# Attention with a delta rule, then two expert layers: w1 in larger transfers, chunk steps in halves, four preparation banks

## Chip, cores and metric

The kernel runs on one core of a Trainium2 chip. The metric is the device time of one execution in microseconds. Six names are used for the engines: PE (TensorE), DVE (VectorE), ACT (ScalarE), POOL (GpSimd), SP (SyncE, which only issues transfers here) and the DMA queues.

## What is computed

Three layers follow one another on float32 data. The first is a gated linear attention with a delta rule, for 4 x 8 heads of 768 steps and 48 features; the second routes 3072 tokens of 384 features to 8 experts by shares that are balanced in 8 rounds; the third is a bilinear layer.

```python
def _attn_ref(q, k, v, beta):
    k_n = k / (np.linalg.norm(k, axis=-1, keepdims=True) + 1e-06)
    for t in range(S):
        y[:, :, t] = einsum('bhd,bhde->bhe', q[:, :, t], state)
        v_old = einsum('bhde,bhd->bhe', state, kt)
        state = state + bt * einsum('bhd,bhe->bhde', kt, vt - v_old)

def _moe_ref(x, w_gate, w1, w2):
    P = exp(x @ w_gate - max)
    for _ in range(8):
        P /= P.sum(1) + 1e-09; P /= P.sum(0) + 1e-09; P *= N / E
    for e in range(E):
        out += P[:, e:e + 1] * (np.maximum(x @ w1[e], 0.0) @ w2[e])

def _moe2_ref(x, w1, w2, w3, w_out):
    return ((x @ w1) * (x @ w2) @ w3) @ w_out
```

## The kernel before

**Three parts.** `attention` (lines 57 to 791) is one block of instructions, written out without loops; `route` (826 to 1072) and `bilinear` (1075 to 1241) share a second block, with hardware loops. All orders between engines are written by hand as semaphore waits. Every engine works through its own list in order, so an instruction that waits holds back all behind it.

**Attention.** The 768 steps are cut in chunks of 64 (CHUNK), two chunks make a group, six groups are the six bodies g = 0 to 5 of `loop` (207). 32 heads are 16 pairs; a pair is two heads in the two halves of the 128 partitions. Before the loop and in each body TensorE prepares later groups: `keys` (transposes of k, then `grams`) and `queries` (transposes of q, then `products`), through the preparation banks `prep_bank`, two PSUM banks used in turn and emptied by ScalarE (`copy_turned`, `copy_wide`). VectorE inverts 32 x 32 blocks for the next group in `invert` (514), a chain of 31 steps j; between its steps, in fixed slots (`between`, 554), it does its parts of the present group: SUBTRACT0, UPDATE0, SUBTRACT1 and the norms. `compose` (685) puts the blocks together to the inverse of a chunk.

**A chunk** is four steps on TensorE (748 to 775): residual (state times keys, VectorE subtracts it from v), write (inverse times residual, ScalarE copies it as `delta`, 445), output (state times queries plus gates times delta, ScalarE copies it as `y`, 442) and update (keys times delta, VectorE adds it to `state`, 552). Each step is done in QUADS = 4 parts of four pairs, one PSUM bank each. Behind the update, `turn_x` transposes y for the experts, `take_x` (388) copies it to `x_raw`, and GpSimd's `split_x` (283) makes a high and a low part of x.

**Fillers.** `fold` (198) cuts the product of v3 and v_out, needed only by the last layer, into 80 units (16 groups of transposes and 64 products); `fill` puts them between TensorE's steps, spread evenly over the 39 steps of bodies 0 to 2, and `take` lets ScalarE copy their results at the same places.

**The first expert's weights** are loaded into `w_raw` in the last body (234 to 241), rearranged by `feature_rows` (49) since features lie in another order on the partitions than in memory: six transfers of 64 partitions for each block of 128 columns of w1. ScalarE casts them (452 to 456) into the high parts, GpSimd's `split_w` (294) makes the low parts.

**Experts.** For each expert e and tile of 512 tokens, `make(f)` is nine matmuls for block f of the hidden layer, `use(f)` nine matmuls of the second product, two blocks later. `hidden` (931) on ScalarE and `low_part` (957) on VectorE make the two parts of the hidden layer. `scale` (963) multiplies a finished tile by the shares in `p_wide`, and GpSimd's `add` (901) adds it to `acc`. In an expert's last tile the next expert's weights are cast and split as soon as the old block is used (943 to 953, `split1`, `split2`); SP loads them into four stage buffers (`load`, 852). Before the experts' first tiles are finished, the balancing of the shares (`sinkhorn`, 977) runs on VectorE and GpSimd between the low parts; the shares go to memory and come back spread over all partitions (872 to 879, `load_shares`).

## Time and profile before

| | us |
|---|---|
| median of 3 runs | 2368.37 |
| lowest, highest | 2368.09, 2372.1 |
| the profiled execution | 2368.53 |
| its span, first to last instruction | 2366.8 |
| TensorE busy | 2234.5 (94%) |
| VectorE, ScalarE, GpSimd busy | 676.2, 521.6, 502.4 |
| mean granted TensorE clock | 0.955 |

The span is divided by the parts of the program: attention ends at about 443 us, the experts at about 2039 us, and the bilinear layer takes the rest. The granted clock is given as a share of full speed (1.00 is 2.4 GHz, 0.50 is 1.2 GHz); a mean between the two says how much of a stretch was spent at each. In a timeline a row gives the start, the duration, the engine, the line, the operation with its operands and how many equal ones it merges; square brackets show how long the engine was idle before it and what released it. "issue" there means that nothing in the profile released it.

### The profile page before, as it was taken

How to read it: one execution, taken by the hardware profiler on the slowest of the kernel's cores; microseconds unless marked ns; L12 is line 12 of the kernel's file. 1: busy time of each engine (PE TensorE's matmuls, PEld its weight loads, DVE VectorE, ACT ScalarE, POOL GpSimd, SP SyncE). 2: the span in 40 equal slices, each digit the busy share in tenths (PEclk: the TensorE clock that was granted, in tenths of full speed). 3: DMA queues.
4: the chain of work that ended last, by engine and by line, in shares of the span. 5: the costliest groups of instructions: out<-in, count | busy, mean ns of one | idle time of the engine just before them, and what ended most of it. 6: DMA issues, size and time to landing. Idle time of an engine off the chain costs nothing.

```text
span 2366.8 us, 42637 instructions
## 1 busy us (share of the span) xinstructions
PE 2234.5 (94%) x16734; PEld 1870.3 (79%) x16734; DVE 676.2 (29%) x1264; ACT 521.6 (22%) x965; POOL 502.4 (21%) x419
## 2 busy tenths in 40 slices
PE   4899888688999999999999999999999999999996
PEld 4777778577888888888888888888888888788885
DVE  6764554332222222222222222222222222311111
ACT  2333333211121121121112112112112211322221
POOL 1221122401230131131122103113012210522321
PEclk7898877798999999999999999999999999999998
DMA  9443412010020020011001002001100100100000
GB/s 150 74 73 58 63 29 68 2 41 10 8 64 4 9 60 11 9 30 36 9 12 59 9 5 62 9 9 36 31 9 18 53 9 4 53 14 13 13 19 21
DMA packets 181889, 74.95 MB, mean 32 GB/s; under 512 B 129576, under 2 KB 174632, under 8 KB 181800
## 3 DMA queue, kind: packets, MB, share of 16 engines
q1 hardware_dynamic: 179784, 68.91, 13.0%
q10 hardware_dynamic: 2016, 4.72, 0.6%
q8 instruction: 72, 1.18, 0.2%
q14 instruction: 17, 0.14, 0.0%
HBM read 67.22 MB, written 6.39 MB: 31 GB/s over the span
## 4 chain that ended last, share of the span: by engine, by line
PE 77%; DVE 1%; issue 1%; SPq 1%; DMA 0%; POOL 0%; ACT 0%; DVEq 0%; ACTq 0%; POOLq 0%
PE mbank L1047 33%; PE mbank L1061 32%; PE mbank L1218 8%; PE mbank L1233 4%; SPq L855 1%; DVE sums L985 0%; DVE x_lo L1180 0%; DMA p_wide<-p_rows 0%; POOL acc L905 0%; DMA stage<-v3o 0%; DVE scaled L969 0%; DVE h_lo L960 0%; DVE x_hi L1183 0%; SPq L857 0%; DMA p_rows<-by_token 0%
## 5 line engine op out<-in xcount | busy, mean ns | idle before, releaser
L1047 PE MATMUL mbank<-x_hi,weights 128*128 x2304 | 713.7, 391 | 25.1 <-DVE h_lo L960 23.7
L1061 PE MATMUL mbank<-h_hi,weights 128*128 128x512 f32 x2304 | 709.8, 389 | 0.0
L960 DVE SCALAR_TENSOR_TENSOR h_lo<-mbank,h_hi 128x512 fp32r<-128x512 f32 x384 | 265.5, 692 | 961.1 <-ACT h_hi L934 961.0
L1047 PEld LDWEIGHTS mbank<-x_hi,weights 128*128 128x128 f32 x2304 | 434.6, 189 | 116.7 <-issue 26.4
L934 ACT ACTIVATE h_hi<-mbank 128x512 fp32r<-128x512 f32 x384 | 229.6, 598 | 1255.2 <-PE mbank L1047 1255.2
L1061 PEld LDWEIGHTS mbank<-h_hi,weights 128*128 128x128 f32 x2304 | 433.1, 188 | 90.0
L1047 PE MATMUL mbank<-x_lo,weights 128*128 x1152 | 450.2, 391 | 0.0
L1061 PE MATMUL mbank<-h_lo,weights 128*128 128x512 f32 x1152 | 448.3, 389 | 0.0
L905 POOL TENSOR_TENSOR acc<-acc,scaled 128x512 f32 (+1 forms) x144 | 182.3, 1295 | 1122.7 <-DVE scaled L969 1083.4
L1047 PEld LDWEIGHTS mbank<-x_lo,weights 128*128 128x128 f32 x1152 | 217.5, 189 | 45.3
L1061 PEld LDWEIGHTS mbank<-h_lo,weights 128*128 128x128 f32 x1152 | 216.5, 188 | 44.9
L1218 PE MATMUL mbank<-x_lo,weights 128*128 128x512 f32 x864 | 205.5, 393 | 5.2 <-DVE x_lo L1180 3.5
L1218 PEld LDWEIGHTS mbank<-x_lo,weights 128*128 128x128 f32 x864 | 162.1, 189 | 39.7 <-DVE x_lo L1180 5.4
L969 DVE TENSOR_TENSOR scaled<-mbank,p_wide 128x512 f32<-128x512 f32 x144 | 90.8, 685 | 249.2 <-PE mbank L1061 227.7
L1127 POOL TENSOR_TENSOR h_lo<-scaled,h_hi 128x512 fp32r<-128x512 f32 x48 | 62.0, 1292 | 208.3 <-ACT h_hi L1152 208.3
L1233 PE MATMUL mbank<-x_hi,h_hi 128*128 128x384 f32 x384 | 98.0, 336 | 0.0
L1191 DVE TENSOR_TENSOR scaled<-mbank,p_wide 128x512 f32<-128x512 f32 x48 | 33.2, 692 | 215.7 <-PE mbank L1218 212.8
L909 POOL TENSOR_TENSOR weights<-stage,weights 128x384 fp32r<-128x384 f32 x64 | 64.6, 1015 | 117.7 <-ACT weights L948 117.7
L1233 PEld LDWEIGHTS mbank<-x_hi,h_hi 128*128 128x128 f32 x384 | 70.3, 188 | 2.8
L532 DVE TENSOR_TENSOR d_prob<-d_prob,prod 128x31 f32<-128x31 f32 (+15 forms) x186 | 71.8, 386 | 2.3
L527 DVE TENSOR_TENSOR prod<-l_prob,d_prob 128x31 f32<-128x31 f32 (+15 forms) x186 | 68.5, 368 | 6.4
L1233 PE MATMUL mbank<-x_hi,h_lo 128*128 128x384 f32 x192 | 64.6, 337 | 0.0
(129 smaller groups left out, 1483.8 us busy)
## 6 DMA issues: line engine op xcount, KB each, us to landing
stage<-in_moe_w_dram SPq DMA_DIRECT2D x72, 192.0 KB, 2.4
p_wide<-p_rows SPq DMA_DIRECT2D x48, 256.0 KB, 3.2
stage<-in_moe_w_dram SPq DMA_DIRECT2D x336, 32.0 KB
k_pad<-in_k_dram SPq DMA_DIRECT2D x12, 384.0 KB, 6.8
k_rows<-in_k_dram SPq DMA_DIRECT2D x24, 192.0 KB, 5.2
q_pad<-in_q_dram SPq DMA_DIRECT2D x12, 384.0 KB, 7.0
v_raw<-in_v_dram SPq DMA_DIRECT2D x24, 192.0 KB, 4.3
out_dram<-stage SPq DMA_DIRECT2D x24, 192.0 KB
```

The lines of the kernel that those rows point to most:

```text
L527: ins = dve.tensor_tensor(part, l_prob[:, j + 1:, j].unsqueeze(2).to_broadcast(shape), d_prob[:, j, 0:j + 1].unsqueeze(1).to_broadcast(sha ...
L532: step(dve.tensor_tensor(grown, grown, part, ALU.add), 2 * j + 3)
L905: pool.tensor_tensor(tile, tile, scaled[:, k], ALU.add).then_inc(added, 1)
L909: pool.tensor_tensor(w1_lo[:, f], stage1[:, f % RING], w1_hi[:, f].bitcast(F32), ALU.subtract).then_inc(low1, 1)
L934: act.activation(h_hi[:, f % RING], banks[f % 2][:], ACT.Relu).then_inc(high_h, 1)
L960: dve.scalar_tensor_tensor(h_lo[:, f % RING], banks[f % 2][:], 0.0, h_hi[:, f % RING].bitcast(F32), ALU.max, ALU.subtract).then_inc(low_h, 1)
L969: dve.tensor_tensor(scaled[:, k], banks[2 + K * s + k][:], p_wide[:, s], ALU.mult).then_inc(scaled_ready, 1)
L1047: mm = pe.matmul(banks[f % 2][:], w[:, f, rows], x[:, tile], start=first, stop=(k == K - 1 and x is x_lo))
L1061: mm = pe.matmul(banks[2 + K * s + k][:], w[:, f, cols], h[:, f % RING], start=(f == 0 and w is w2_hi and h is h_hi), stop=(f == FC - 1 an ...
L1127: pool.tensor_tensor(h_lo[:, f % RING], ab_sb[:, f % 2], h_hi[:, f % RING].bitcast(F32), ALU.subtract).then_inc(ab_low, 1)
L1218: mm = pe.matmul(bank[:], w[:, f, rows], z[:, s, k], start=first, stop=(k == K - 1 and z is z_lo))
L1233: mm = pe.matmul(banks[4 + u][:, 0:DM], h[:, f % RING, cols], w[:, f], start=(f == 0 and h is h_hi and w is u_hi), stop=(f == FC - 1 and h ...
```

## The change

- The steps of a chunk are done in two halves of eight pairs (QUADS = 2), one bank each, so VectorE's slots are two instead of four for each step, and ScalarE's copies of delta are twice as wide. The four banks that the halves leave are used so: two become preparation banks, of which there are now four. The grams and products wait for the transposes of the half of the pairs that they read.
- The fold units are spread over steps 4 to 43 instead of 0 to 39.
- w1 is held by feature block (k) first, so its rearranged transfers have rows of 512 or 1024 columns instead of 128. The first expert's w1 is loaded in six transfers in body 4 and w2 in body 5; both are cast and split in seven pieces, spread over body 5 on ScalarE. At the start the gate weights are loaded last.
- In the expert part w1 comes in halves of four blocks, six transfers each; the first half for expert 1 is issued ahead of the wait for the shares. Expert 0 writes its scaled tiles to `acc` instead of adding to it; the clear of `acc` is gone.

```diff
-QUADS = B
+QUADS = 2
...
-SUBTRACT0 = (4, 5, 6, 7)
-UPDATE0 = (14, 15, 16, 17)
-SUBTRACT1 = (18, 19, 20, 21)
+SUBTRACT0 = (4, 6)
+UPDATE0 = (14, 16)
+SUBTRACT1 = (18, 20)
...
-        prep_bank, v3_bank, v3o_bank = banks[4:6], banks[6], banks[7]
+        prep_bank, v3_bank, v3o_bank = banks[2:6], banks[6], banks[7]
...
+        w1_raw = w_raw[:, 0].rearrange("q (k m) -> q k m", k=K)
+        PIECES = [(0, slice(k * F, (k + 1) * F)) for k in range(K)] + [(1, slice(i * 2 * DM, (i + 1) * 2 * DM)) for i in range(4)]
...
-        FOLD_STEPS = sum(STEPS[:FOLD_BODIES])
+        FOLD_FROM, FOLD_STEPS = 4, sum(STEPS[:FOLD_BODIES]) + 4
         FOLDS = 2 * FC + FC * FC
 
         def folds(g, step):
-            at = min(sum(STEPS[:g]) + step, FOLD_STEPS)
-            return range(FOLDS * at // FOLD_STEPS, FOLDS * min(at + 1, FOLD_STEPS) // FOLD_STEPS)
+            at = sum(STEPS[:g]) + step - FOLD_FROM
+            first, end = (min(max(i, 0), FOLD_STEPS - FOLD_FROM) for i in (at, at + 1))
+            return range(FOLDS * first // (FOLD_STEPS - FOLD_FROM), FOLDS * end // (FOLD_STEPS - FOLD_FROM))
...
+                if nxt and not nxt2:
+                    sp.wait_ge(made, at_t(g) + COMPOSE)
+                    for k, rows, src in feature_rows(w1[0]):
+                        sp.dma_start(w1_raw[rows, k], src).then_inc(w1_loaded, 16)
                 if not nxt:
-                    sp.wait_ge(upd_done, TURNS * g)
                     sp.wait_ge(made, at_q(g) + TURN)
                     sp.wait_ge(inv_ready, 2 * g + 2)
-                    for f in range(FC):
-                        for k, rows, src in feature_rows(w1[0][:, f * 128:(f + 1) * 128]):
-                            sp.dma_start(w_raw[rows, 0, f, k * 128:(k + 1) * 128], src).then_inc(w_loaded, 16)
-                    sp.dma_start(w_raw[:, 1], w2[0].rearrange("(f p) n -> p f n", p=128)).then_inc(w_loaded, 16)
+                    sp.dma_start(w_raw[:, 1].rearrange("q (f n) -> q f n", f=FC), w2[0].rearrange("(f p) n -> p f n", p=128)
+                                 ).then_inc(w2_loaded, 16)
...
+            sp.dma_start(v_out_sb[:], v_out.rearrange("(m p) n -> p m n", p=128)).then_inc(vo_loaded, 16)
+            load_k(2)
             for k, rows, src in feature_rows(w_gate):
                 sp.dma_start(gate_raw[rows, k], src).then_inc(gate_loaded, 16)
-            sp.dma_start(v_out_sb[:], v_out.rearrange("(m p) n -> p m n", p=128)).then_inc(vo_loaded, 16)
-            load_k(2)
...
+                m, part = PIECES[i]
                 pool.wait_ge(w_high, i + 1)
-                pool.tensor_tensor(w_lo[:, m, fs], w_raw[:, m, fs], w_hi[:, m, fs].bitcast(F32), ALU.subtract).then_inc(w_low, 1)
+                pool.tensor_tensor(w_flat[:, 2 + m, part], w_raw[:, m, part], w_flat[:, m, part].bitcast(F32), ALU.subtract
+                                   ).then_inc(w_low, 1)
...
                 if nxt:
+                    split_x(g, 0)
                     values(g + 1, 1 - par)
                 else:
-                    for i in range(FC):
+                    for i in range(2):
+                        split_w(i)
+                    split_x(g, 0)
+                    for i in range(2, len(PIECES)):
                         split_w(i)
                     split_x(g, 1)
...
+            def high_w(g, pieces):
+                if g < GROUPS - 1:
+                    return
+                for i in pieces:
+                    m, part = PIECES[i]
+                    act.wait_ge(w2_loaded if m else w1_loaded, 16 if m else 32 * PARTS)
+                    act.copy(w_flat[:, m, part], w_raw[:, m, part]).then_inc(w_high, 1)
...
+                high_w(g, (0,))
...
-                                act.copy(y[:, b].rearrange("q i (j d) -> q j i d", j=QP),
-                                         src.rearrange("q (j i d) -> q j i d", j=QP, i=PARTS)).then_inc(ready, 1)
+                                for i in range(B // QUADS):
+                                    one = src[:, i * PARTS * HALF:(i + 1) * PARTS * HALF]
+                                    ins = act.copy(y[:, b * (B // QUADS) + i].rearrange("q i (j d) -> q j i d", d=D // PARTS),
+                                                   one.rearrange("q (j i d) -> q j i d", i=PARTS, d=D // PARTS))
+                                ins.then_inc(ready, 1)
...
+                        high_w(g, (((1,), (2,)), ((4,), (5, 6)))[c][out is y])
...
-                    if c == 0 and not nxt:
-                        act.wait_ge(w_loaded, 16 * (2 * PARTS * FC + 1))
-                        for i in range(FC):
-                            m, fs = i % 2, slice(i // 2 * 2, i // 2 * 2 + 2)
-                            act.copy(w_hi[:, m, fs], w_raw[:, m, fs]).then_inc(w_high, 1)
+                    high_w(g, (3,) if c == 0 else ())
...
-                if at + n >= 2:
-                    pe.wait_ge(copied, at + n - 1)
-                return prep_bank[(at + n) % 2]
+                if at + n >= 4:
+                    pe.wait_ge(copied, at + n - 3)
+                return prep_bank[(at + n) % 4]
...
-                pe.wait_ge(copied, at_k(g) + TURN)
                 for j in range(WIDE):
+                    pe.wait_ge(copied, at_k(g) + TURN // 2 * (j % 2 + 1))
                     grams(at_k(g), j, par)
...
+                    if n >= 2:
+                        pe.wait_ge(copied, at_t(g) + n - 1)
...
+        w1_hi, w1_lo = (weights[:, i].rearrange("q f n -> q (f n)").rearrange("q (k f m) -> q k f m", k=K, f=FC) for i in (0, 2))
+        w2_hi, w2_lo = weights[:, 1], weights[:, 3]
+        stage1 = sb("stage1", [128, K, RING, 128])
...
+        def load(e, half):
+            sp.wait_ge(low1, FC * e + RING * half + RING + FC)
+            cols = slice(half * RING * 128, (half + 1) * RING * 128)
+            for k, rows, src in feature_rows(w1[e + 1][:, cols]):
+                sp.dma_start(stage1[rows, k].rearrange("q f m -> q (f m)"), src).then_inc(st1_loaded, 16)
+            for s in range(RING):
+                load_rest(FC * e + RING * half + s, s, w2_in[e + 1, RING * half + s])
+
+        def load_last(half):
+            sp.wait_ge(low1, FC * (E - 1) + RING * half + RING + FC)
+            cols = slice(half * RING * 128, (half + 1) * RING * 128)
+            sp.dma_start(stage1[:].rearrange("q k f m -> q k (f m)"), v1[:, cols].rearrange("(k p) m -> p k m", p=128)
+                         ).then_inc(st1_loaded, 32 * PARTS)
+            for s in range(RING):
+                load_rest(FC * (E - 1) + RING * half + s, s, v2_in[RING * half + s])
...
+        load(0, 0)
         sp.wait_ge(turned, 1)
         for a in range(4):
             sp.dma_start(p_out[a], by_token[a * 32:(a + 1) * 32].rearrange("q (b i) -> q b i", i=32)).then_inc(p_stored, 16)
         sp.wait_ge(p_stored, 64)
-        with sp.Fori(0, E - 1) as e:
-            for f in range(RING):
-                load(FC * e + f, f, e + 1, f)
+        with sp.Fori(0, E - 2) as e:
             load_shares(e)
-            for f in range(RING, FC):
-                load(FC * e + f, f - RING, e + 1, f)
-        for f in range(RING):
-            load_last(FC * (E - 1) + f, f, f)
+            load(e, 1)
+            load(e + 1, 0)
+        load_shares(E - 2)
+        load(E - 2, 1)
+        load_last(0)
         load_shares(E - 1)
-        for f in range(RING, FC):
-            load_last(FC * (E - 1) + f, f - RING, f)
+        load_last(1)
...
-        pool.memset(acc, 0.0).then_inc(acc_zero, 1)
-        pool.wait_ge(acc_zero, 1)
...
+        def first(n):
+            pool.wait_ge(scaled_ready, 3 * n + K + 4)
+            pool.sem_inc(added, K)
...
+        with pool.Fori(0, TILES - 1) as g:
+            first(g)
+        splits(0)
+        first(TILES - 1)
+        with pool.Fori(1, E) as e:
+            pool.wait_ge(added, 3 * TILES * e + 3)
+            pool.sem_inc(waited, 1)
+            with pool.Fori(0, TILES - 1) as g:
+                add(TILES * e + g, g)
+            splits(e)
...
-                    act.wait_ge(st1_loaded[f % RING], 64 * PARTS * e + 32 * PARTS * (f // RING) + 32 * PARTS)
-                    act.copy(w1_hi[:, f], stage1[:, f % RING]).then_inc(high1, 1)
+                    act.wait_ge(st1_loaded, 64 * PARTS * e + 32 * PARTS * (f // RING) + 32 * PARTS)
+                    act.copy(w1_hi[:, :, f], stage1[:, :, f % RING]).then_inc(high1, 1)
...
+        def scale_first(g2, s):
+            n = 2 * g2 + s
+            dve.wait_ge(p_loaded[s], 16 * g2 + 16)
+            dve.wait_ge(g2_done, FC * n + FC + RING)
+            for k in range(K):
+                dve.tensor_tensor(ac[:, k, bass.ds(n * T, T)], banks[2 + K * s + k][:], p_wide[:, s], ALU.mult
+                                  ).then_inc(scaled_ready, 1)
```

## Rows read from the trace of the kernel before

**Rows 1.** Stretches: us, busy us of each engine, PE clock, DMA share, GB/s.

```profile
300.00:360.00 60.00, 51.41 (x1361) 46.40 (x1358) 35.06 (x93) 23.77 (x48) 14.06 (x9) 0.80 0.19 29
...
560.00:600.00 40.00, 40.00 (x178) 33.13 (x177) 8.28 (x13) 5.98 (x10) 3.79 (x3) 1.00 0.02 7
```

**Rows 2.** Waits of TensorE from 443 us: total, times, longest (us).

```profile
PE mbank L1047 <- DVE h_lo L960: 23.7, 3, 17.4
```

**Rows 3.** Chain that ended last, in order of time: start us, us, what.

```profile
451.42 5.49 DVE sums L985
...
460.59 4.19 PE mbank L1047 x9
...
503.66 0.59 SPq L855
...
524.46 3.60 DMA p_wide<-p_rows
...
541.34 4.20 PE mbank L1047 x9
545.55 2.61 PE mbank L1061 x9
548.15 2.05 PE mbank L1047 x9
```

**Rows 4.** Timeline of GpSimd, first wait of the experts.

```profile
449.01 7.86 POOL L894 MEMSET acc<- 128x9216 f32 x1
```

**Rows 5.** Timeline of TensorE, end of attention; in brackets idle before, releaser.

```profile
422.69 0.45 PE L743 MATMUL bank<-state,q_turned 48*64 48x48 f32 x4 [10.41 <-ACT delta L445]
...
433.28 0.95 PE L712 MATMUL bank<-ident,y 64*64 64x64 f32 x16
437.57 0.76 PE L722 MATMUL bank<-x_hi,gate_hi 128*128 128x512 f32 x1 [3.33 <-POOL x_lo L291]
```

**Rows 6.** Timelines of SP, ScalarE and GpSimd, end of attention.

```profile
380.72 27.48 SPq L240 DMA_DIRECT2D w_raw<-in_moe_w_dram  x48
...
416.37 5.96 ACT L456 CAST weights<-w_raw 128x768 fp32r<-128x768 f32 x8 [7.74 <-DMA w_raw<-in_moe_w_dram]
...
409.32 1.81 POOL L291 TENSOR_TENSOR x_lo<-x_raw,x_hi 128x768 fp32r<-128x768 f32 x1
417.27 14.17 POOL L297 TENSOR_TENSOR weights<-w_raw,weights 128x768 fp32r<-128x768 f32 x8 [6.14 <-ACT weights L456]
```

**Rows 7.** Timeline of TensorE in three preparation steps.

```profile
179.90 1.15 PE L610 MATMUL bank<-ident,q_pad 128*128 128x128 f32 x8 [0.24 <-ACT q_turned L343]
...
199.03 0.43 PE L621 MATMUL bank<-k_turned 48*32 48x64 f32 x6 [4.49 <-issue]
...
328.69 2.10 PE L621 MATMUL bank<-k_turned 48*32 48x64 f32 x133 [0.68 <-ACT k_turned L343]
```

**Rows 8.** Timelines of TensorE, SP, ScalarE and VectorE around the first body.

```profile
64.05 1.11 PE L643 MATMUL bank<-ident,v_sb 128*128 128x128 f32 x4 [12.05 <-ACT v_turned L372]
...
46.51 3.59 SPq L261 DMA_DIRECT2D gate_raw<-in_moe_w_gate_dram  x6
...
58.00 4.65 SPq L216 DMA_DIRECT2D b_raw<-in_beta_dram  x4
...
61.34 2.19 ACT L416 ACTIVATE t_turned<-d_turned,in_block 128x1024 f32<-128x1024 f32 x2 [8.37 <-DVE d_turned L536]
...
72.38 0.35 DVE L546 TENSOR_TENSOR delta<-v_raw,bank 128x192 f32<-128x192 f32 x1
```

**Rows 9.** Timelines of TensorE and ScalarE in the fifth body.

```profile
363.25 4.14 PE L743 MATMUL bank<-delta,t_turned 64*64 64x48 f32 x64 [1.73 <-DVE delta L546]
...
346.08 0.32 ACT L445 COPY delta<-bank 128x192 f32<-128x192 f32 x1 [1.19 <-PE bank L743]
```

**Rows 10.** Timelines of SP and ScalarE in the last tile of an expert.

```profile
847.82 4.29 SPq L855 DMA_DIRECT2D stage<-in_moe_w_dram  x6
...
853.85 0.51 ACT L948 CAST weights<-stage 128x384 fp32r<-128x384 f32 x1 [1.09 <-DMA stage<-in_moe_w_dram]
```

More of the change, by code:

```diff
@@ L839, in route @@
     ordered, turned, p_stored = sem("ordered"), sem("turned"), sem("p_stored")
-    acc_zero = sem("acc_zero")
     waited = sem("waited")
-    st1_loaded = [sem(f"st1_loaded{i}") for i in range(RING)]
+    st1_loaded = sem("st1_loaded")
     st2_loaded = [sem(f"st2_loaded{i}") for i in range(RING)]
```

77 lines of the change are left out of this document (32 added, 45 removed).

## The prediction

> **What bounds the kernel now.** I read the table of stretches first, then TensorE's waits, then the chain that ended last, then the timelines at the places where TensorE stands still. The reader should see three regimes. In the attention part (up to 443 us) TensorE is the busiest engine, but its clock changes between its two levels: in a typical 60 us it was busy 51.41 us at a mean granted clock of 0.80 [rows 1]. From 560 us on it is busy without a gap at 1.00 [rows 1], one group of nine matmuls after another at 2.05 us each [rows 3]; nothing but less matmul work can shorten that, and the change removes no matmul. Between the two lies the stretch from 405 to 550 us, and there the time is lost: before the expert matmuls TensorE waited 23.7 us in three pieces, the longest 17.4 [rows 2], and before that 10.41 and 3.33 us at the end of attention [rows 5]. So the edits are to be priced at those waits, and at the clock that fell after them.
>
> **The end of attention.** The load of the first expert's weights is issued as 49 transfers that hold the SP queue for 27.48 us from 380.72 [rows 6]. ScalarE waits for them, then makes all eight casts in one piece, 416.37 to 422.33 [rows 6], and only then copies the residual that TensorE needs: idle from 412.28 to 422.69 [rows 5]. Then TensorE runs the rest of the chunk at half clock, from 422.69 to 434.23, waits 3.33 us for the last split of x, and starts the logits at 437.57 [rows 5]. The change loads w1 with six transfers one body earlier and w2 as one early transfer, and cuts the casts into seven pieces, each placed behind the copies that TensorE waits for. Nothing is left of the 10.41 us. What is late next is GpSimd: it does the same 14.17 us of weight splits [rows 6], in a fixed order. Its split of the first half of x ended at 411.13 (409.32 + 1.81); pieces 0 and 1 now run before that, so five remain (one of 1024 columns, four of 768; 14.17/8 = 1.77 us per 768, so 2.36 + 4 x 1.77 = 9.4). They end at about 420.6; the second split of x, some 2.7 us, ends at 423.3. TensorE itself, free to go on from about 413, needs 11.5 us for what stood between 422.69 and 434.23 if its clock stays low, about 6.5 if it stays at full level: done between 419.5 and 424.5, x split by 423 to 428. The clock was at its full level when the idle stretch began, so I take 423.4 for the logits: 14.2 earlier. The logits and what follows took 5.1 us partly at half clock and should take 3.8. Gain **15.5** (bounds 10 and 17).
>
> **The start of the experts, first wait.** Tensor_scalar L985, an operation on 24 columns, took 5.49 us [rows 3], while GpSimd's clear of the accumulator ran from 449.01 for 7.86 us [rows 4]; both end at 456.9. TensorE then idled 4.97 us of the 23.7 and took 4.19 us for its next nine matmuls instead of 2.05 [rows 3]. The change drops the clear, because expert 0 now writes the accumulator instead of adding to it. Gain 4.97 + 2.2 = **7.2**. A rule stands behind that row: the Trainium skill, SBUF — State Buffer, "Who interferes with whom", says that a tensor_scalar that enters a two-port mode and a GpSimd instruction exclude each other for the whole instruction. By that rule the operation becomes short; if it were slow for a reason of its own, the 7.2 would be nought.
>
> **Second wait.** SP issues the weights of the next expert ahead of the routing shares: the batch starts at 503.66, and the shares are transferred at 524.46 in 3.60 us [rows 3]. Then come the scaling and GpSimd's first additions, and TensorE resumes at 541.34 after 17.4 us [rows 2, 3]; its next two groups take 4.20 and 2.61 us where 2.05 is the pace [rows 3], 2.7 lost. With the change that batch is issued at the start of the block, before SP waits for the routing, so the shares start about 20 us earlier, and with the clear gone the whole routing is another 7 us earlier. They then land some 8 us before VectorE can use them, since VectorE first has to finish its low parts of the second tile. TensorE needs tile 0's banks only two groups of nine after tile 1, and the scaling (three operations) is done by then, with no GpSimd addition between. What is late next is nothing: it is the order of the later tiles, which show no wait. Gain 17.4 + 2.7 = **20.1** (bounds 12 and 20.1).
>
> **A price.** The expert part now starts after two idle stretches of about 4 us with logits between. The low clock may reach into its first groups further than before; one slow group of nine costs 2.1 us. I put 1.5 (0 to 4) against the gain.
>
> **Four preparation banks.** Before, TensorE waited 0.24 us in each batch of transposes, as at 179.90, and 0.68 between transposes and products where no fold lies between, as at 328.69 [rows 7]. There are six waits of the first kind in bodies 0 to 2, and in bodies 3 and 4 two waits of 0.24 or 0.16 and three of about 0.68: 3.9 us in all. Against that stand idle pieces of TensorE that nothing in the trace releases, 4.49 us at 199.03 among them [rows 7]; they come inside the densest run of small matmuls, four such runs. If they come from the supply of instructions, being early only makes them longer. So between 0 and 3.9; I take **2.5**. The same edit shortens the start by perhaps **0.5**.
>
> **Halves of eight pairs.** The matmuls are the same. ScalarE's residual copies were 0.32 us for 192 columns [rows 9] and become one of about 0.58; VectorE's 0.35 [rows 8] become 0.6. TensorE spends about 1 us on half a step at full clock, 1.8 at half clock, so the copy of one half is hidden behind the matmuls of the other, with 0.2 us to spare at full clock. That cover is thin: without it each hand-over would cost up to 0.6. VectorE takes its parts in fixed slots between the steps of the inversion, and at 363.25 TensorE waited 1.73 us for one [rows 9]; the first half is ready about 0.6 later than the first quarter was, the last half 0.5 to 1 earlier than the last quarter. I put 0 (5 lost to 3 won over ten such steps).
>
> **Folds four steps later, gate weights later.** In body 0 TensorE stood still until 64.05, the last 12.05 us because a fold's turn stood in its queue ahead of the recurrence [rows 8]. Now it does the first step before that and can start composing at 63.2. But the six gate transfers (3.59 us of issue) move behind the four b_raw transfers, which end at 62.65 [rows 8] with the gate ahead of them; so the gate's own issue now ends there and it lands near 65. ScalarE and VectorE both have to pass it before body 0, which they entered at 61.34 and about 63 [rows 8]: 2.5 to 4 us later. VectorE's first residual slot, 72.38 [rows 8], goes to about 75, with the second two inversion steps behind. TensorE then starts the output step about 5 us earlier than now, but owes the eight folds of those steps, about 5 us at full clock, and may do the output step at half clock (3.7 more). Two to three us come back in body 3, where the folds now cover waits. Taken as **0** (4 lost to 4 won).
>
> **The sum.** 15.5 + 7.2 + 20.1 - 1.5 + 2.5 + 0.5 = 44.3. The profiled execution took 2368.53 us (span 2366.8), the median was 2368.37, so both give the same: 2368.4 - 44.3 = **2324**.
>
> **The experts' weight batches.** They go from rolling single blocks to halves of four. In the last tile of an expert, the second half can be issued only when the fourth block is split, about 846; six transfers took 4.29 us to issue [rows 10], so the last lands near 853 to 854, where ScalarE waits for it in front of the next hidden activation at 852.2. Today's wait there is of the same kind, 1.09 us at 853.85 [rows 10], and TensorE shows none. The activation is needed by a group that starts at about 858.3, so there are 4 us of cover. The price is nought.
>
> **Rivals.**
> (a) Late halves. If six transfers of 64 partitions take more than about 6 us after the last issue, TensorE waits in each of eight changes of weights; at 8 us it is 2 us each, 16 in all: 2340. The Trainium skill, DMA: Bandwidth & Descriptors, "Rules for kernel authors", says that transfers to disjoint partition halves serialize, which speaks for this rival. Against it speaks that the pieces are longer, 2 KB a row instead of 512 B, and that the same bytes come through now. Chance 0.05.
> (b) The shares or the routing stay late, since they have another limit than SP's batch: half of the 20.1 is not had, 2335. Or L985 is slow by itself, 2331. Together 0.08.
> (c) The tail gives only 5 to 10, because the weight pieces on ScalarE or GpSimd's backlog meet a low clock: 2331. Chance 0.12.
> (d) Body 0 with the late gate and the supply of instructions take more than assumed: 2331. Chance 0.15.
> (e) The attention part gains more, because fewer gaps keep the clock at its full level. A mean clock of 0.80 means two fifths of the time at the low level [rows 1]; 12 us less is possible: 2313. Chance 0.12.
> (f) Slower than before: the hand-overs of halves. Of 12 chunks with four hand-overs, all would cost 0.6 us, 29 us, and these gaps hold the clock at its lower level for 25 us more: 2378. It decides at 44 us lost, so nearly every hand-over must be uncovered; for it speaks that the spare is 0.2 us, against it that one half's matmuls hide the other's copy. Chance 0.02.
>
> **How the numbers follow.** The forecast, 2324, has 0.46; its own range is 2318 to 2330. The range over the cases takes in (a) to (e) apart from their far ends: 2311 to 2338. Within 0.2% (4.7 us, about what a measurement of this kernel can tell from no change) is only a mixture of (c), (d) and (f): 0.01. Slower is (f): 0.02. Faster: 0.97.
>
> **What would show it.** Right: the 10.41 us wait for L445 gone and the logits near 423; L985 at a fraction of a us; no TensorE wait over 2 us between the expert start and 550; the shares transferred before 500; the experts' pace of 2.05 us unchanged from there to the end. Wrong: a wait for st1_loaded that reaches TensorE at each change of weights; waits for the ScalarE copies of halves in every step; the attention part longer than before minus the tail; a mean clock in the attention part below 0.8.

## The result, and the profile after

| | before | after |
|---|---|---|
| median (runs) | 2369.15 us (4) | 2345.33 us (4) |
| lowest, highest | 2368.09, 2372.1 | 2343.81, 2352.19 |
| profiled execution, its span | 2368.53, 2366.8 | 2345.07, 2343.3 |

The ratio is 0.9903, interval 0.9882 to 0.9925. The change is faster, as forecast, but by 23.5 us in the profiled executions where 44.3 were forecast, and 2345 lies outside the range of 2311 to 2338.

Stages of the span, cut at the same work of TensorE in both kernels (us). The experts end where the bilinear layer's first wait begins:

| | first logits of group 4 | of group 5 | first expert matmul | experts | bilinear |
|---|---|---|---|---|---|
| before | 398.5 | 437.6 | 443.9 | 1597.5 | 325.4 |
| after | 398.9 | 425.2 | 431.9 | 1585.7 | 325.6 |

So 12.0 us came from ahead of the experts (18.5 forecast), 11.8 from the experts (25.8 forecast).

The stretches that answer to [rows 1] (us, busy us of PE, PEld, DVE, ACT, POOL, PE clock, DMA share, GB/s):

```profile
300.00:360.00 60.00, 53.27 (x1409) 50.21 (x1411) 39.03 (x87) 22.42 (x46) 15.38 (x10) 0.74 0.25 54
560.00:600.00 40.00, 40.00 (x178) 33.11 (x177) 8.80 (x13) 5.98 (x10) 0.00 (x0) 1.00 0.02 7
```

The steady pace of the experts is unchanged. The attention part is as long as before up to its tail, at a lower granted clock in this stretch. TensorE's waits from the first expert matmul on, to set beside [rows 2]:

```profile
PE mbank L1091 <- DVE h_lo L995: 12.3, 8, 3.9
PE mbank L1091 <- DVEq L1044: 1.4, 1, 1.4
```

The 1.4 us stand ahead of the first expert matmul, as in the kernel before. Of the 23.7 us in three waits the longest, 17.4, is gone, and eight waits of 12.3 us in all are left. One, 3.9 us, lies at the start; the chain there, beside [rows 3]:

```profile
431.57 7.77 issue
439.34 0.39 POOL sums L919
...
441.85 4.20 PE mbank L1091 x9
446.05 2.48 PE mbank L1105 x9
448.53 2.04 PE mbank L1091 x9
```

What this wait goes back to is not VectorE's h_lo but GpSimd's first reduction over the partitions: it starts 7.40 us after the first expert matmul (431.94). In the kernel before it started 4.84 us after it (443.91):

```profile
448.75 0.38 POOL L893 PARTITION_ALL_REDUCE sums<-sums  x1 [11.33 <-issue]
```

Then the first group takes 4.20 us, as in [rows 3].

The other seven waits, 0.8 to 1.5 us each and 8.4 in all, lie at the seven changes from one expert's weights to the next. The eighth change, to the bilinear layer, has one plain transfer in place of the six, and no wait. The chain at the second change:

```profile
812.55 1.03 POOL weights L937
813.60 0.07 SPq L881
...
817.53 6.92 DMA stage<-in_moe_w_dram
...
825.30 0.60 ACT h_hi L969
825.93 0.70 DVE h_lo L995
826.63 0.04 issue
826.68 2.34 PE mbank L1091 x9
```

SP issues the second half of w1 as soon as the fourth block is split, the last of its six transfers lands 6.92 us after SP began to issue it, ScalarE's cast of it stands ahead of the hidden activation, and TensorE waits for the low part of that activation. The group behind the wait takes 2.34 us. The same place at the first change, on SP and on ScalarE:

```profile
616.90 4.26 SPq L881 DMA_DIRECT2D stage<-in_moe_w_dram  x6
```

```profile
627.38 0.51 ACT L983 CAST weights<-stage 128x384 fp32r<-128x384 f32 x1 [8.89 <-DMA stage<-in_moe_w_dram]
627.80 0.51 ACT L988 CAST weights<-stage 128x384 fp32r<-128x384 f32 x1
628.21 0.59 ACT L969 ACTIVATE h_hi<-mbank 128x512 fp32r<-128x512 f32 x1
```

ScalarE stood 8.89 us, against 1.09 in [rows 10], and went on 6.2 us after the end of the issue (621.16). In [rows 10] it went on 1.7 us after it (852.11 to 853.85). Those six transfers had the same arrangement of rows, but 32 KB each; these have 128 KB.

The end of attention, beside [rows 5] and [rows 6], on TensorE and then GpSimd:

```profile
425.21 0.77 PE L741 MATMUL bank<-x_hi,gate_hi 128*128 128x512 f32 x1 [5.01 <-POOL x_lo L295]
```

```profile
412.66 5.91 POOL L301 TENSOR_TENSOR weights<-w_raw,weights 128x1024 fp32r<-128x1024 f32 x3
418.84 3.58 POOL L301 TENSOR_TENSOR weights<-w_raw,weights 128x768 fp32r<-128x768 f32 x2 [0.27 <-ACT weights L423]
422.36 0.82 POOL L293 CAST x_hi<-x_raw 128x768 fp32r<-128x768 f32 x1
423.26 1.80 POOL L295 TENSOR_TENSOR x_lo<-x_raw,x_hi 128x768 fp32r<-128x768 f32 x1
```

The 10.41 us wait is gone. GpSimd now works with hardly a gap from the first split of x to the second, and TensorE waits 5.01 us for it.

### The profile page after: what moved, and what is told of

Read it like the earlier page. It is cut to its first block, busy times and chain, and to the rows that moved or that the text cites. A ratio compares the mean times of both kernels' runs of the same rounds, so it can differ in the third digit from the quotient of the medians.

```text
span 2343.3 us, 41609 instructions
## 1 busy us (share of the span) xinstructions
PE 2225.7 (95%) x16734; PEld 1865.2 (80%) x16734; DVE 673.8 (29%) x1216; ACT 512.7 (22%) x940; POOL 473.0 (20%) x399
## 4 chain that ended last, share of the span: by engine, by line
PE 77%; DMA 2%; issue 1%; SPq 1%; DVE 0%; ACT 0%; POOL 0%; ACTq 0%; DVEq 0%; POOLq 0%
PE mbank L1091 32%; PE mbank L1105 32%; PE mbank L1262 9%; PE mbank L1277 4%; DMA stage<-in_moe_w_dram 2%; SPq L881 1%; DVE h_lo L995 0%; POOL weights L937 0%; ACT h_hi L969 0%; ACT weights L983 0%; DVE x_lo L1224 0%; DVE stage L1240 0%; DVE scaled L1012 0%; DVEq L840 0%; DVE scaled L1235 0%
## 5 line engine op out<-in xcount | busy, mean ns | idle before, releaser
L1091 PE MATMUL mbank<-x_hi,weights 128*128 x2304 | 712.7, 391 | 13.8 <-DVE h_lo L995 12.3
L933 POOL TENSOR_TENSOR acc<-acc,scaled 128x512 f32 (+1 forms) x126 | 160.2, 1299 | 1009.2 <-DVE scaled L1012 1009.2
L1012 DVE TENSOR_TENSOR scaled<-mbank,p_wide 128x512 f32<-128x512 f32 x126 | 79.3, 685 | 205.8 <-PE mbank L1105 205.8
L937 POOL TENSOR_TENSOR weights<-stage,weights 128x384 fp32r<-128x384 f32 x64 | 64.6, 1015 | 237.7 <-issue 129.8
L1235 DVE TENSOR_TENSOR scaled<-mbank,p_wide 128x512 f32<-128x512 f32 x48 | 33.2, 692 | 215.7 <-PE mbank L1262 214.4
L942 POOL TENSOR_TENSOR weights<-stage,weights 128x384 fp32r<-128x384 f32 x64 | 64.2, 1013 | 8.3 <-ACT weights L988 8.3
```

The source lines that it names most:

```text
L933: pool.tensor_tensor(tile, tile, scaled[:, k], ALU.add).then_inc(added, 1)
L937: pool.tensor_tensor(w1_lo[:, :, f], stage1[:, :, f % RING], w1_hi[:, :, f].bitcast(F32), ALU.subtract).then_inc(low1, 1)
L942: pool.tensor_tensor(w2_lo[:, f], stage2[:, f % RING], w2_hi[:, f].bitcast(F32), ALU.subtract).then_inc(low2, 1)
L1012: dve.tensor_tensor(scaled[:, k], banks[2 + K * s + k][:], p_wide[:, s], ALU.mult).then_inc(scaled_ready, 1)
L1091: mm = pe.matmul(banks[f % 2][:], w[:, k, f], x[:, tile], start=first, stop=(k == K - 1 and x is x_lo))
```

## The experiments

A profiled span lies about 1.8 us below the time of its execution.

### The seven waits at the changes of weights

**Activation ahead of the cast.** The cast of block f is moved behind the next hidden activation:

```diff
                 if f < FC:
                     hidden(n, f)
-                    act.wait_ge(st1_loaded, 64 * PARTS * e + 32 * PARTS * (f // RING) + 32 * PARTS)
-                    act.copy(w1_hi[:, :, f], stage1[:, :, f % RING]).then_inc(high1, 1)
+                for a in (f,) if f < RING else (f - 1,) if RING < f <= FC else ():
+                    act.wait_ge(st1_loaded, 64 * PARTS * e + 32 * PARTS * (a // RING) + 32 * PARTS)
+                    act.copy(w1_hi[:, :, a], stage1[:, :, a % RING]).then_inc(high1, 1)
```

> The changed kernel, but in an expert's last tile ScalarE takes the next hidden activation ahead of the cast that waits for the second half of w1 (casts of blocks 4 to 7 stand one step later). Theory A (the seven TensorE waits of 0.82 to 1.53 us, 8.43 us in all, come from ScalarE standing in front of that transfer): all seven are gone, the expert part from its first matmul to the bilinear part's first wait is 1577.3 us or a little less instead of 1585.7, the kernel about 2336. Theory B (the waits come from something else at the change of weights, such as GpSimd's splits): the seven waits stay, 2345.

2337.97 us (2335.93 to 2339.4), ratio 0.9873 [0.9855, 0.9891]. The expert part is 1574.5 us, 11.2 less than after: 8.4 of waits, and some 2 us from the groups behind them, which took 2.34 us at a pace of 2.04. All seven waits are gone, though ScalarE still waits for the transfer up to 5.9 us. What is left is the wait at the start:

```profile
PE mbank L1092 <- DVE h_lo L996: 4.0, 1, 4.0
```

**Where the transfer's time comes from.** The same six transfers with the source as plain neighbouring rows, and then one transfer for all. Both runs leave the features of w1 in the wrong order, so their results are wrong and they only price the transfers:

```diff
-            for k, rows, src in feature_rows(w1[e + 1][:, cols]):
+            for k, rows, src in [(k, HEADS[h], w1[e + 1][k * 128 + h * 64:k * 128 + h * 64 + 64, cols]) for k in range(K) for h in range(2)]:
```

> The changed kernel, but the six transfers of each half of w1 read 64 neighbouring rows of the matrix instead of the rearranged rows (4 groups of 16), so the features of w1 are in the wrong order; number, size and row length of the transfers are the same. Theory A1 (the half is late because a rearranged transfer is carried by few DMA engines, four groups in the source): ScalarE's wait of 8.89 us falls below 5 us and the seven TensorE waits go. Theory A2 (late because of the size, 786 KB in six pieces, whatever their pattern): both stay as they are, 8.9 and 8.4 us.

2338.46 us (one run), expert part 1570.5. The seven waits are gone too. On SP, on ScalarE, and TensorE's waits:

```profile
620.11 3.80 SPq L881 DMA_DIRECT2D stage<-in_moe_w_dram  x6
```

```profile
626.36 0.51 ACT L983 CAST weights<-stage 128x384 fp32r<-128x384 f32 x1 [5.63 <-DMA stage<-in_moe_w_dram]
```

```profile
PE mbank L1091 <- DVE h_lo L995: 1.6, 1, 1.6
```

Same bytes, same partitions, same number of transfers: only the arrangement of the source rows differs, and with it the 6.2 us from the end of the issue to the cast become 2.5 (623.91 to 626.36). Two stretches in which nothing but transfers of such a half is in flight, after and then this run:

```profile
619.00:621.00 2.00, 2.00 (x10) 1.65 (x10) 0.21 (x1) 0.00 (x0) 0.00 (x0) 1.00 0.25 92
```

```profile
622.00:624.00 2.00, 2.00 (x10) 1.67 (x9) 0.00 (x0) 0.00 (x0) 0.00 (x0) 1.00 0.66 182
```

The rearranged transfers keep the 16 DMA engines busy for 0.25 and move 92 GB/s, the plain ones 0.66 and 182, so it is not the total bandwidth that the slow ones lack. The Trainium skill, DMA: Bandwidth & Descriptors, "Rules for kernel authors", says that the number of engines a transfer uses is set by the slowest dimension, larger than one, of its access patterns; the rearranged source has a dimension of 4 there. By that rule each is confined to 4 of the 16 engines, and the trace agrees: 0.25 is a quarter. The semaphore of these transfers agrees as well. The trace has 30 updates of it for the six rearranged ones, and 96, sixteen each, for the six plain ones; of the 30, six came 0.42 us after the end of each issue, which leaves four each.

The kernel before had the same arrangement and did not suffer, since six of its transfers brought a quarter of the bytes. So it takes both, the slow pattern and the larger batch.

This run also lacks most of the wait at the start, 1.6 us where after has 3.9; this is taken up with the next experiment.

> The changed kernel, but each half of w1 is one plain transfer over 128 partitions instead of six rearranged ones, so the features of w1 are in the wrong order. If issuing six is what takes the time (4.26 us of SP): ScalarE's wait falls by about 4 us beyond what the plain six transfers give. Under both A1 and A2 no TensorE wait is left at the changes of weights; under A2 only because the issue is 4 us shorter, with ScalarE still waiting about 4 to 5 us.

2337.48 us (one run), expert part 1575.0; ScalarE's waits for the stage fell from 61.9 us in 8 to 19.4 in 8, the longest 4.1 (plain rows: 29.3, longest 5.6), and TensorE's seven are gone. Compared with plain rows ScalarE waits less and the kernel gains nothing by it, since TensorE no longer waited; the wait at the start is 4.5 us here.

### The start of the experts

**Batch behind the routing's wait again.** The first half batch goes back behind the store of the shares, its place before:

```diff
-        load(0, 0)
         sp.wait_ge(turned, 1)
...
         sp.wait_ge(p_stored, 64)
+        load(0, 0)
```

> The changed kernel, but the first batch of expert 1 is issued behind the shares' stores again, as before. It prices the term that was put at 20.1 us and shows what GpSimd's first reduction does when no batch is issued at the start of the block. Theory C (the batch at the block's start delays GpSimd's first all-reduce by 2.7 us): the reduction comes 5.8 us after the end of attention instead of 8.5, and TensorE's wait of 3.92 falls to 1.35 or so. Theory D (GpSimd's delay is its own): it stays at 8.5. In both the shares come later by the issue of the batch, about 7 us now (ten transfers), which should still be hidden by the 8 us of cover or cost up to 3 us.

2343.81 us (2338.82 to 2346.61), ratio 0.989 [0.9867, 0.9913]. On GpSimd, on TensorE, and TensorE's waits:

```profile
442.45 0.38 POOL L919 PARTITION_ALL_REDUCE sums<-sums  x1 [11.86 <-issue]
```

```profile
444.95 0.73 PE L1091 MATMUL mbank<-x_hi,weights 128*128 x2 [1.51 <-DVE h_lo L995]
```

```profile
PE mbank L1091 <- DVE h_lo L995: 9.4, 8, 2.1
```

The first reduction is back at 4.98 us after the first expert matmul, and the first wait is 1.5 us; the longest, 2.1, is one of the seven at the changes of weights. So the batch at the start of the block delays GpSimd's first reduction by 2.4 us. The expert part is 5.2 us shorter (1580.5). The medians differ by 1.5 only, with ranges that overlap.

What it is in the batch that delays GpSimd stays open. It is not the number of transfers. The run with plain rows issues the same ten at the same place and has the reduction at 5.05 us; the run with one transfer for w1 issues five and has it at 7.98:

```profile
443.88 0.38 POOL L919 PARTITION_ALL_REDUCE sums<-sums  x1 [11.75 <-issue]
```

```profile
443.22 0.38 POOL L919 PARTITION_ALL_REDUCE sums<-sums  x1 [14.68 <-issue]
```

So plain rows alone, with the early batch and with the cast in front, give an expert part of 1570.5 us, 15.2 less than after.

And with the late batch no 17.4 us wait comes back. So the early issue, to which the forecast gave the gain, is not needed to remove that wait. What else removed it is read from the timelines of SP, and no run tests it by itself. The shares' first transfer is issued 80.6 us after the first expert matmul in the kernel before, 57.8 in after and 58.5 here. The batch ahead of it took 20.8 us in the kernel before, a queue of 28 transfers from 503.66 to 524.46 [rows 3], and 6.1 us here, ten transfers. That is 14.7 of the 22.1 us between 80.6 and 58.5; the clear of `acc`, now gone, stood ahead of the routing too. The addition to `acc` ahead of TensorE's next group is also gone.

**Clear of acc put back** in front of GpSimd's reductions:

```diff
+        pool.memset(acc, 0.0).then_inc(acc_zero, 1)
+        pool.wait_ge(acc_zero, 1)
         with pool.Fori(0, ROUNDS) as i:
```

> The changed kernel with the clear of the accumulator back on GpSimd behind its first reduction, and VectorE waiting for it before it scales tile 0. It measures the term of 7.2 us by itself. If the clear holds VectorE's tensor_scalar: that operation takes over 5 us again, TensorE waits 4 to 5 us more and runs a slow group after it: the expert part 5 to 7 us longer than 1585.7. If not: the same.

2356.34 us (one run), expert part 4.9 us longer. The rest of the distance to after's 2345.33 lies ahead of the experts, which start at 438.3 us here. On GpSimd, then on VectorE:

```profile
445.89 7.85 POOL L921 MEMSET acc<- 128x9216 f32 x1
```

```profile
448.30 5.47 DVE L1034 TENSOR_SCALAR sums<-sums 128x24 f32<-128x24 f32 x1
```

Both end within 0.1 us of 453.75, as they did together in [rows 3] and [rows 4]. The slow operation is made by the clear; in after it took 0.18 us. The rule of the Trainium skill cited in the prediction agrees. The term was 7.2; here the clear costs 4.9.

### The tail of attention

**Next activation first, batch behind the first reduction, and the split of x ahead of the last two weight pieces.** The edit of the first experiment, and:

```diff
+        sp.wait_ge(top_all, 1)
         load(0, 0)
...
-                    for i in range(2, len(PIECES)):
+                    for i in range(2, len(PIECES) - 2):
                         split_w(i)
                     split_x(g, 1)
+                    for i in range(len(PIECES) - 2, len(PIECES)):
+                        split_w(i)
```

with ScalarE's pieces 5 and 6 behind its copy of x in the same way.

> Three edits of the changed kernel that the experiments point to: the hidden activation ahead of the cast (e1), the first batch issued only when GpSimd's first reduction is done, and in the last body the second split of x ahead of the last two weight pieces, on ScalarE and GpSimd. By theory C the reduction is back at 4.9 us after TensorE's first expert matmul: the expert part near 1570. The last logits should come about 3 us earlier against those of group 4 (25.6 to 26.4 us apart now, then about 23), since TensorE's 5.0 us wait for x shrinks to 2 or 3, but the attention block may then end on the last weight piece instead. Together the kernel near 2330; if the split's order gives nothing 2333.

2329.53 us (2326.81 to 2334.59), ratio 0.9849 [0.9832, 0.9865]. The first reduction is 5.00 us after the first expert matmul, the wait for x 3.33 us instead of 5.01, and from the logits of group 4 to those of group 5 it is 24.3 us instead of 26.3 (25.5 to 26.5 in the other runs with after's attention code):

```profile
420.25 1.80 POOL L295 TENSOR_TENSOR x_lo<-x_raw,x_hi 128x768 fp32r<-128x768 f32 x1
422.02 3.59 POOL L301 TENSOR_TENSOR weights<-w_raw,weights 128x768 fp32r<-128x768 f32 x2
```

### The recurrence: halves, banks, folds, gate

**Quarters with two preparation banks, as before, and halves with two banks.**

```diff
-QUADS = 2
+QUADS = B
...
-        prep_bank, v3_bank, v3o_bank = banks[2:6], banks[6], banks[7]
+        prep_bank, v3_bank, v3o_bank = banks[4:6], banks[6], banks[7]
```

> The changed kernel, but the steps of a chunk are in quarters again with the old slots on VectorE, and there are two preparation banks again; everything else of the change stays. The prediction put 2.5 us on the banks and 0 on the halves: by it this kernel is 2.5 us slower than the changed one, 2348. Theory E (the earliness that the banks give is taken back by instruction supply, and the halves cost 0.9 us at each of the second chunk's waits for VectorE in bodies 3 and 4): 2344 to 2346, with the waits for VectorE's delta at 1.7 us again instead of 2.6.

> The changed kernel with halves, but with two preparation banks instead of four; the waits for the transposes stay split in halves of the pairs. It parts the banks from the halves. By the prediction the banks give 2.5 us: 2348. Under theory E they give nothing: 2345 within 1.5, with short waits of TensorE for ScalarE's copies of transposes back and the unreleased waits in the grams shorter by as much.

Quarters 2352.47 us (2346.83 to 2353.93), halves with two banks 2354.22 (2349.11 to 2360.15), after 2345.33. The differences: the banks 8.9 us with halves, where 2.5 was the term; the halves by themselves -1.8, within the ranges, where 0 was the term. The 8.9 is uncertain by several us, since after's ranges over 2343.81 to 2352.19. Each kernel also has a ratio to runs of the kernel before that were made along with it: 0.9903 for after and 0.9949 for two banks, which is 10.9 us, and 0.9932 for quarters. The profiles give 5.2 us: the logits of group 4 start at 407.7 with two banks and at 402.5 in the mean of the runs with after's attention code (below). All three are above 2.5. The waits that come back with two banks are too few for any of them:

```profile
PE bank L627 <- ACT q_turned L351: 1.7, 5, 0.7
PE bank L627 <- ACT k_turned L351: 1.3, 3, 0.8
...
PE bank L647 <- ACT q_turned L351: 0.5, 2, 0.3
```

Halves have a price of their own in the trace: TensorE's waits for VectorE's delta are 7.9 us in 7 in after, 5.0 in 7 in the quarters of before, and the output steps of the two chunks of a body lie 15.5 us apart in bodies 3 and 4, before 14.8.

**Folds, and gate.** Folds at step 0 again; gate transfers ahead of the b_raw transfers again; both:

```diff
-FOLD_FROM, FOLD_STEPS = 4, sum(STEPS[:FOLD_BODIES]) + 4
+FOLD_FROM, FOLD_STEPS = 0, sum(STEPS[:FOLD_BODIES])
```

> The changed kernel, but the folds run from step 0 to 38 again. The prediction put 0 on the shift with 4 us either way. Theory F (neutral): 2345 within 2. If the half clock of body 0's output step, 6.8 us instead of 3.8, is a loss that the shift causes: about 3 us faster, 2342. The first body should show TensorE in front of a fold's copy again, with a wait near 12 us, and the folds' cover of body 3's first chunk gone.

> The changed kernel, but the gate weights are loaded ahead of v_out and the third group of keys, as before. The prediction: ScalarE passes the gate before body 0 without waiting, so it enters body 0 near 61.3 instead of 67.0 us; TensorE's wait of 2.98 us for the first composition's copies goes, and body 0's first output step starts some 3 us earlier. Theory G (this carries through): 2342. Theory H (lost again at VectorE's slots or to the clock): 2345.

> The changed kernel with halves and four preparation banks, but the folds from step 0 and the gate ahead. By theory I with the 7 us that banks and halves gave: logits of group 4 near 393, the kernel near 2339. By theory J: 2345 or slower.

Folds 2347.9 (2345.36 to 2350.76), gate 2347.6 (2343.78 to 2349.9), both 2342.77 us (2341.99 to 2344.48). ScalarE enters body 0 behind the gate, in after at 67.00, with the gate first at 61.18:

```profile
66.89 0.21 ACT L486 CAST gate_hi<-gate_raw 128x24 fp32r<-128x24 f32 x1 [13.32 <-DMA gate_raw<-in_moe_w_gate_dram]
67.00 2.19 ACT L432 ACTIVATE t_turned<-d_turned,in_block 128x1024 f32<-128x1024 f32 x2
```

```profile
61.18 2.19 ACT L432 ACTIVATE t_turned<-d_turned,in_block 128x1024 f32<-128x1024 f32 x2 [8.37 <-DVE d_turned L553]
```

The starts of the output steps of chunk 0 of bodies 0 to 4, then the logits of group 4, from the profiles (body 0 of before and after: 84.2, 78.8):

| | body 1 | 2 | 3 | 4 | logits |
|---|---|---|---|---|---|
| before | 151.7 | 223.5 | 292.0 | 352.4 | 398.5 |
| after | 151.5 | 220.1 | 292.9 | 351.7 | 398.9 |
| gate and folds as before | 152.0 | 223.7 | 291.6 | 350.0 | 397.9 |

In these profiles late folds win 3 to 4 us in body 2, where fewer are left to do, and pay them back with more in body 3. Neither edit alone can be told from nothing. Both undone are 2.6 us faster than after by the medians, and not faster by the ratios (0.9901 and 0.9903), so they can't be told from nothing either.

**The loads alone**: quarters, two banks, folds and gate as before; only the transfers, casts and the accumulator's first write are new.

> The changed kernel with quarters and two preparation banks, the folds from step 0 and the gate weights ahead of v_out, as before; left of the change are the larger transfers, the casts in pieces, and expert 0 without the clear. It asks why the attention part up to the logits of group 4 was 4 to 8 us later in the single undoings than in the kernel before (398.5). Theory I (the shift of the folds together with the late gate costs this): logits of group 4 at 398 to 400, the kernel at 2346 to 2348 although banks and halves are undone. Theory J (the early loads or other parts cost it): 404 to 408, the kernel 2353 or slower.

2348.38 us (2345.01 to 2350.19), ratio 0.9919 [0.9904, 0.9934]. Most of the gain of the change is had by this part, 20.8 of 23.8 us by the medians. The other four together are worth 3.1 us by the medians and 3.8 by the ratios.

### Everything together, and the spread of one program

> The changed kernel with everything the runs so far favour: at a change of weights the next hidden activation stands ahead of the cast, the first weight batch is issued behind GpSimd's first reduction, the last two weight pieces stand behind the copies and the split of x, the gate's transfers are back ahead of b_raw, and the folds are back at step 0. If the parts add: expert part 1570.4 as in e12, logits of group 5 less group 4 24.3 as in e12, logits of group 4 at 397.9 as in e10: span about 2325, time 2327 (2323 to 2331), against 2329.5 of e12 alone. Rival: gate and folds are worth nothing once the spread between executions is averaged: 2329.5, as e12. Other rival: the folds at step 0 cost 1.5 to 3 as their waits did in e7: 2331.

2326.2 us (2321.43 to 2327.59, 5 runs), ratio 0.9821 [0.9802, 0.9839]: 19 us less than after and the fastest of all. That it is near the time that was forecast for the change is chance, since it holds edits that the forecast did not price. It is 3.3 us less than without gate and folds, with intervals that still touch. The profile gives 24.0 us from logits to logits, and behind the first expert matmul a wait of 0.6 us and no other until the bilinear layer:

```profile
PE mbank L1266 <- DVE x_lo L1228: 4.4, 2, 3.6
PE bank L743 <- POOL x_lo L295: 3.3, 1, 3.3
PE mbank L1095 <- DVEq L1048: 1.4, 1, 1.4
PE bank L751 <- ACT logit_t L411: 0.8, 1, 0.8
PE mbank L1095 <- DVE h_lo L999: 0.6, 1, 0.6
```

> The kernel before, unchanged, once more with a profile. Theory: the attention part of one and the same program differs between executions by several us, as the starts of the logits of group 4 at 397.9 to 406.7 in kernels with identical attention code suggest; then this profile may start them up to 9 us later or as before at 398.5, and the expert part stays at 1597.5 within 1. Rival: it is fixed by where the instructions of a kernel lie, so the same program gives 398.5 again within 0.5 and the spread belongs to the edits.

> The changed kernel, unchanged, once more with a profile. By the theory of spread between executions the logits of group 4 start anywhere from 398 to 407; by the rival at 398.9 within 0.5. The expert part is 1585.7 within 1 by both, and the distance from logits of group 4 to logits of group 5 is 26.3 within 0.7.

Before: 2366.74 us, logits of group 4 at 400.1 (398.5 the first time), 36.6 us from there to the logits of group 5 (39.1). After: 2350.56 us, at 402.4 (398.9), 26.5 us (26.3). The expert parts are 1597.2 and 1585.4, within 0.3 us of the first time. So the rival falls: the attention part of one program differs by 3.5 us between executions, and this second pair is 16.2 us apart where the first is 23.5. The eight profiles with after's attention code start these logits at 397.9 to 406.7, 402.5 in the mean (398.9, 402.4, 401.5, 406.7, 403.1, 404.3, 405.5, 397.9, of which the last had the tail edited, behind this point). Two of them at the same place, after and then the run with the late batch:

```profile
128.38 1.90 PE L638 MATMUL bank<-k_turned 48*32 48x64 f32 x91 [2.69 <-issue]
```

```profile
128.57 2.77 PE L638 MATMUL bank<-k_turned 48*32 48x64 f32 x91 [2.69 <-issue]
```

The same idle time of 2.69 us, the same 91 matmuls, and 1.90 or 2.77 us for them: the mean granted clock from 128 to 132 was 0.67 in the one and 0.53 in the other. Part of the spread is the clock, which after equal gaps does not fall at equal times.

## Why the prediction came out wrong

Its side was right, its size was not: 44.3 forecast, 23.5 had. By its own steps:

**The experts' weight batches, "the price is nought": the step that failed most.** It took the landing time from the rolling blocks of before, put the last transfer at 853 to 854 and the activation at 852.2, and found 4 us of cover. But those blocks are a quarter of the size. A rearranged batch of 768 KB moves at 92 GB/s, and ScalarE could go on 6.2 us after the end of the issue, not 1.7; it stood 8.89 us. Price 11.2 us (the first experiment), where nought was put. Rival (a), "late halves", had the place and the mechanism, but had TensorE wait only for what goes beyond 6 us; it waited 0.8 to 1.5 us at each of seven changes. The rival had 0.05 of the chance. Its cause is another than disjoint partition halves: the run with plain rows keeps the halves and is fast.

**Second wait, 20.1.** The 17.4 and 2.7 us went as forecast, but that was in part luck. The reason given, the early issue, was not needed: with the late batch the wait stays away. And that issue cost 5.2 us: GpSimd's first reduction came 2.4 us later, TensorE waited as much longer, and the first group of nine then took 4.20 us. What in the batch delays GpSimd is open. The prediction listed what the batch is moved past on SP and not what it delays on GpSimd. These two steps are what is missing in the experts: with both mended, 1896.0 us lie from the first expert matmul to the end (run of the tail), in the kernel before 1922.9, so 26.9 are had where 25.8 were forecast. That the sum fits so well is luck again, as the clear costs 4.9 and not 7.2.

**First wait, 7.2.** The mechanism is shown, the size was too large; putting the clear back costs 4.9.

**The tail, 15.5.** The idle 10.41 us went, GpSimd is what is late next, as it said, and the logits came 12.8 us nearer to those of group 4, where 14.2 were forecast. GpSimd's backlog was put at 9.4 us and took 9.5 (5.91 and 3.58), but it began at 412.7 instead of 411.1 and x was split at 425.1, not 423.3. From the logits to the experts nothing was gained (6.7 us, before 6.3; the prediction's 5.1 stops short of the first expert matmul), where 1.3 was. So 12.4 of 15.5. The second pair of profiles gives less, 10.1 and -1.0.

**Banks, start, halves, folds and gate: 3.0 forecast, -0.4 in the profiled pair.** By the loads-only run all of them are worth 3.1 us in the medians, but this agreement does not bear out the parts. The banks are worth more than their 2.5 (8.9 by the medians), the halves came out at -1.8 and folds and gate at -2.6 (term 0 for both), the last two within what the runs can't tell from nothing. Two executions of the same program differ by 3.5, so one pair of profiles can't judge a term of 3. "Two to three us come back in body 3" has the wrong sign: body 3 loses, body 2 wins. The logits of group 4 with after's attention code are on average 3 us later than the mean of before's two (402.5 against 399.3). It is left open what brings that: the loads alone have them at 402.9, but in one execution, and two executions of before don't fix its mean.

**The clock at the experts' start, 1.5.** The first two groups after the wait took 4.20 and 2.48 us, 2.6 above the pace.

**Range and chances.** The failed step had no bounds of its own, only a rival of 0.05. With the measured 11.2 us and the 5.2 of the early batch the forecast is 2340, outside the range already; both belonged into the bounds of the sum. The rest, to 2345, is the tail and the spread of the attention part.

## What to carry to other kernels

When rearranged transfers are made larger, the landing time is a new number. The same pattern was there 1.7 us after the end of its issue at 32 KB a transfer, and 6.2 us after it at 128 KB. So take the time from transfers with both the same source pattern and the same bytes, or from the rate at which the pattern moves them, and put no cast that waits for one ahead of an activation that another engine needs. A batch issued early can be paid for by whoever else uses the start of the block; here it was GpSimd's first reduction. And price an edit to a long chain of small matmuls by medians of several runs, since one profile of this kernel differs from the next by as much as most terms.

## What had not been expected of the hardware

- Six transfers of 128 KB kept the DMA engines busy for 0.25 at 92 GB/s and were there 6.2 us after the end of their issue when the source was rearranged in four groups of 16 rows; with neighbouring rows, at the same partitions, it was 0.66, 182 GB/s and 2.5 us.
- GpSimd's first partition reduction started 7.40 us after the first expert matmul with ten transfers issued at the start of the block, 4.98 without them, and 5.05 with ten transfers of plain rows.
- Two preparation banks cost 8.9 us of median (uncertain by several us), although the waits that the trace names add to 3.5 us; the rest shows in no wait's name.
- After the same 2.69 us idle stretch in the same program part, the same matmuls took 1.90 or 2.77 us.
